# Reordering the opening of a 16-pair attention kernel: zero fills, ramp rows, loads and weight loads

## The diff under test

Zero fills of the operand buffers move from VectorE to GpSimd, so VectorE begins with the ramp of `s`. Half of pair 0's q and k loads and all of pair 1's are issued by ScalarE. The ramp rows of pair 0 are copied from SBUF instead of from DRAM. The turns of `w_sg` are interleaved with pair 0's splits, and two of pair 0's copies go from GpSimd to ScalarE. `w_in` and `w_out` are loaded in four parts, behind v of pairs 2, 4, 6 and 8, and the three small loads (`g_ln`, `w_gate`, `w_local`) behind v of pair 3. Stage 0 stands ahead of the loops, which start at g = 1. The unused `ident_bf` goes.

```diff
+        weights_in = [sem(f"weights_in{u}") for u in range(2)]
...
+        def load_kq(eng, m, heads=(0, 1)):
+            b = m % 2
+            for u in heads:
+                for raw, src in ((k_raw, kf), (q_raw, qf)):
+                    eng.dma_start(raw[b][:, 0:FULL, u, :],
+                                  src[2 * m + u, 0:FULL * P, :].rearrange("(t p) d -> p t d", p=P)).then_inc(kq_in[b], 16)
+
+        def load_kq_tail(eng, m, rows, src):
+            b = m % 2
+            eng.dma_start(k_raw[b][rows, FULL, :, :],
+                          src[2 * m:2 * m + 2, FULL * P:S, :].rearrange("u p d -> p u d")).then_inc(kq_in[b], 16)
...
+            def pass_aug(dst, head, side, cols):
+
+                sp.dma_start(dst.bitcast(F32), aug[head:head + 1, side, :, cols]).then_inc(aug_in[0], 16)
+
+            def load_weights(k):
+                sp.dma_start(win_raw[:, k, :], w_in[k * P:(k + 1) * P, :]).then_inc(weights_in[k % 2], 16)
+                sp.dma_start(wout_raw[:, k, :], w_out[k * P:(k + 1) * P, :]).then_inc(weights_in[k % 2], 16)
...
+            def load_small():
+                with nc.allow_non_contiguous_dma("small"):
+                    sp.dma_start(gcol[:, :], g_ln.rearrange("(k p) -> p k", p=P)).then_inc(misc_in, 16)
+                    sp.dma_start(wgate[:, :, 0:E], w_gate.rearrange("(k p) e -> p k e", p=P)).then_inc(misc_in, 16)
+                    sp.dma_start(wgate[:, :, E:E + 1], w_local.rearrange("(k p) e -> p k e", p=P)).then_inc(misc_in, 16)
...
             sp.dma_start(s_rows[:, :], sf).then_inc(s_in, 16)
-            load_kq(0)
+            load_kq(sp, 0, (0,))
+            load_kq_tail(sp, 0, TOP, kf)
             sp.dma_start(wsg_raw[:, 0:FULL, :],
                          w_sg[0:FULL * P, :].rearrange("(t p) n -> p t n", p=P)).then_inc(w_sg_landed, 16)
             sp.dma_start(wsg_raw[0:LAST, FULL, :], w_sg[FULL * P:S, :]).then_inc(w_sg_landed, 16)
-            load_kq(1)
-            with nc.allow_non_contiguous_dma("small"):
-                sp.dma_start(gcol[:, :], g_ln.rearrange("(k p) -> p k", p=P)).then_inc(misc_in, 16)
-                sp.dma_start(wgate[:, :, 0:E], w_gate.rearrange("(k p) e -> p k e", p=P)).then_inc(misc_in, 16)
-                sp.dma_start(wgate[:, :, E:E + 1], w_local.rearrange("(k p) e -> p k e", p=P)).then_inc(misc_in, 16)
+            sp.wait_ge(consts, 2)
             sp.wait_ge(aug_built, 6)
+
+            pass_aug(k2[1][AUG_ROWS[1], :], 1, 0, slice(0, S))
+            pass_aug(q2[0][AUG_ROWS[0], Q_ALL[0]], 0, 1, slice(0, S))
+            pass_aug(q2[1][AUG_ROWS[1], Q_TAIL[1]], 1, 1, TAIL)
+            pass_aug(q2[1][AUG_ROWS[1], Q_MAIN[1]], 1, 1, MAIN)
             sp.dma_start(aug_k_dram, aug[:, 0, :, :]).then_inc(aug_stored, 16)
             sp.dma_start(aug_q_dram[:, :, BOTH_ALL[0]], aug[:, 1, :, :]).then_inc(aug_stored, 16)
             sp.dma_start(aug_q_dram[:, :, BOTH_TAIL[1]], aug[:, 1, :, TAIL]).then_inc(aug_stored, 16)
-            sp.wait_ge(aug_stored, 48)
-            sp.wait_ge(consts, 2)
-            load_aug(0)
             sp.wait_ge(k2_copied, 1)
-            load_aug_k(0)
+            sp.dma_start(k2[0][AUG_ROWS[0], :].bitcast(F32), aug[0:1, 0, :, :]).then_inc(aug_k_in[0], 16)
             sp.wait_ge(late_sets, 4)
             load_v(0)
-            sp.dma_start(win_raw[:, :, :], w_in.rearrange("(k p) n -> p k n", p=P)).then_inc(w_in_landed, 16)
-            sp.dma_start(wout_raw[:, :, :], w_out.rearrange("(k p) n -> p k n", p=P)).then_inc(w_out_landed, 16)
-            sp.wait_ge(consts, 3)
+            sp.wait_ge(aug_stored, 48)
+            sp.wait_ge(consts, 4)
             for m in range(1, PAIRS):
                 if m >= 2:
                     sp.wait_ge(scored[1][3], m - 1)
                 load_aug(m)
                 if m + 1 < PAIRS and m >= 1:
                     sp.wait_ge(k_turned, m)
-                    load_kq(m + 1)
+                    sp.wait_ge(tails_turned, m)
+                    load_kq(sp, m + 1)
+                    load_kq_tail(sp, m + 1, TOP, kf)
+                    load_kq_tail(sp, m + 1, BOTTOM, qf)
                 sp.wait_ge(k2_copied, m + 1)
                 load_aug_k(m)
                 if m >= 2:
                     sp.wait_ge(av_done[0], m - 1)
                 load_v(m)
+                if m in (2, 4, 6, 8):
+                    load_weights(m // 2 - 1)
+                if m == 3:
+                    load_small()
...
+            def clear_set(first):
+
+                for u in range(2):
+                    if u == 0:
+                        nc.gpsimd.memset(k2[first + 1][TOP, :].bitcast(F32), 0.0)
+                    nc.gpsimd.memset(q2[first + u][:, :].bitcast(F32), 0.0)
+                    zero = nc.gpsimd.memset(q1[first + u][:, Q_ZERO[u]].bitcast(F32), 0.0)
+                    if first == 0 or u == 1:
+                        zero.then_inc(consts, 1)
...
+            clear_set(0)
+            nc.gpsimd.memset(wsg_h[:, FULL, :].bitcast(F32), 0.0)
+            nc.gpsimd.memset(wsg_l[:, FULL, :].bitcast(F32), 0.0).then_inc(consts, 1)
...
+            clear_set(2)
...
-                if n == 0:
-                    pool.wait_ge(w_in_landed, 16)
-                    pool.wait_ge(w_out_landed, 16)
+                if n % 4 == 0:
+                    pool.wait_ge(weights_in[n // 4 % 2], 32 * (n // 8 + 1))
...
+                    if m:
+                        copy_q(m, 0).then_inc(q_copied, 1)
+                        copy_k(k1[c + 1], BOTTOM, k1[c], BOTTOM).then_inc(k1_copied, 1)
...
+            def wsg_high(j):
+                if j == FULL:
+                    act.wait_ge(consts, 3)
+                act.wait_ge(wsg_turned, j + 1)
+                nc.scalar.copy(wsg_h[0:rows_of[j], j, :],
+                               wide_of[j % 2][0:rows_of[j], 0:S]).then_inc(high_done, 1)
+
+            load_kq(act, 0, (1,))
+            load_kq_tail(act, 0, BOTTOM, qf)
+            load_kq(act, 1)
+            load_kq_tail(act, 1, TOP, kf)
+            load_kq_tail(act, 1, BOTTOM, qf)
+
+            split_q(0)
+            split_k(0)
+            wsg_high(0)
+            split_tails(0)
+            wsg_high(1)
+            act.wait_ge(k_high, 1)
+            act.wait_ge(tails_high, 1)
+            nc.scalar.copy(k1[1][BOTTOM, :], k1[0][BOTTOM, :].bitcast(F32)).then_inc(k1_copied, 1)
+            act.wait_ge(consts, 2)
+            nc.scalar.copy(q1[0][OWN[0], Q_ALL[0]], q_flat[OWN[0], BOTH_ALL[0]].bitcast(F32)).then_inc(q_copied, 1)
+            for j in range(2, ST):
+                wsg_high(j)
+            act.wait_ge(aug_stored, 48)
+            for g in range(1, PAIRS + 2):
...
-            for u in range(2):
-                nc.vector.memset(q2[u][:, :].bitcast(F32), 0.0)
-                nc.vector.memset(q1[u][:, Q_ZERO[u]].bitcast(F32), 0.0).then_inc(consts, 1)
-            nc.vector.memset(k2[1][TOP, :].bitcast(F32), 0.0)
-            nc.vector.memset(wsg_h[:, FULL, :].bitcast(F32), 0.0)
-            nc.vector.memset(wsg_l[:, FULL, :].bitcast(F32), 0.0)
...
+                    if m == 0:
+                        dve.wait_ge(consts, 2)
+                    if m == 1:
+                        dve.wait_ge(consts, 4)
...
+            def wsg_low(j):
+                r = rows_of[j]
+                if j == FULL:
+                    dve.wait_ge(consts, 3)
+                dve.wait_ge(high_done, j + 1)
+                nc.vector.tensor_sub(wsg_l[0:r, j, :], wide_of[j % 2][0:r, 0:S],
+                                     wsg_h[0:r, j, :].bitcast(F32)).then_inc(low_done, 1)
...
+            low_q(0, 0)
+            low_q(0, 1)
+            wsg_low(0)
+            low_tails(0)
+            low_k(0)
+            for j in range(1, ST):
+                wsg_low(j)
+            dve.wait_ge(aug_stored, 48)
+            for g in range(1, PAIRS + 3):
...
-                    for u in range(2):
-                        nc.vector.memset(q2[2 + u][:, :].bitcast(F32), 0.0)
-                        nc.vector.memset(q1[2 + u][:, Q_ZERO[u]].bitcast(F32), 0.0)
-                    nc.vector.memset(k2[3][TOP, :].bitcast(F32), 0.0).then_inc(consts, 1)
...
+            def turn_wsg(j):
+                if j == 0:
+                    pe.wait_ge(w_sg_landed, 32)
+                k = rows_of[j]
+                if j >= 2:
+                    pe.wait_ge(low_done, j - 1)
+                for i in range(ST):
+                    r = rows_of[i]
+                    mm = nc.tensor.transpose(wide_of[j % 2][0:k, P * i:P * i + r],
+                                             wsg_raw[0:r, i, P * j:P * j + k], ident[0:r, 0:r])
+                mm.then_inc(wsg_turned, 1)
...
+            pe.wait_ge(pool_own, 4)
+            turn_q(0)
+            turn_k(0)
+            turn_wsg(0)
+            turn_wsg(1)
+            turn_tails(0)
+            for j in range(2, ST):
+                turn_wsg(j)
+            pe.wait_ge(low_done, ST)
+            for g in range(1, PAIRS + 3):
```

(42 more changed lines are left out.)

## The computation

```python
def attention(q, k, v, s):                       # q, k, v: 4 x 8 x 576 x 64, s: 4 x 8 x 576
    scores = q @ k.T / sqrt(64)
    cum = cumsum(maximum(s, 0))
    bias = -(cum[:, None] - cum[None, :])
    scores = where(causal, -1e9, scores + minimum(bias, 0))
    return softmax(scores) @ v

def gated_mlp(x, w_in, g_ln, w_sg, b_sg, w_out): # x: 4 x 576 x 512
    u, v = split(gelu(x @ w_in), 2)
    v = layer_norm(v) * g_ln
    return x + (u * (w_sg @ v + b_sg)) @ w_out   # w_sg mixes the 576 positions ("spatial")

def moe(x, w_gate, w_local, w1, w2):             # 8 experts of 512 x 1024 x 512, one for each token
    return p[e] * (relu(x @ w1[e]) @ w2[e])
```

## Baseline

| | |
|---|---|
| time, median of 3 (lowest to highest) | 812.16 us (811.87 to 814.43) |
| span of the profiled execution | 810.0 us |
| TensorE busy in the span | 754.3 us (93%) |
| chain that ended last | TensorE 90%, VectorE 4%, issue 2%, DMA 1%, ScalarE 1% |
| TensorE busy in 0 to 21.6 us | 8.96 us |
| TensorE busy in 21.6 to 35.0 us | 7.87 of 13.4 us |
| TensorE busy in each later pair stage | 11.40 of 11.40 us (46.8 to 58.2) |
| DMA engines busy in 21.6 to 35.0 us and in 46.8 to 58.2 us | 0.89 and 0.37 |
| issue to landing, median | `w_in` (2,048 KB) 8.9 us, `w_out` (1,024 KB) 11.3 us, one head's q or k (128 KB) 2.5 us, the q tail (32 KB) 2.2 us |

### Profiler output for the unedited kernel

The page is one execution under the profiler, slowest core; times in us unless marked ns, Lnnn a source line. Parts: engine busy times, 40 slices in busy tenths (PEclk is TensorE's granted clock), DMA queues, the critical chain, the costliest instruction groups (busy, mean ns, idle before and its releaser), DMA issues.

```text
span 810.0 us, 15674 instructions
## 1 busy us (share of the span) xinstructions
PE 754.3 (93%) x5035; PEld 651.3 (80%) x5036; DVE 460.7 (57%) x1021; ACT 346.2 (43%) x750; POOL 200.0 (25%) x374
## 2 busy tenths in 40 slices
PE   4699999999799999999999987899999999999992
PEld 2589888888588998987988967688888888887772
DVE  7689999888526435425523547647364564554221
ACT  2477877787433044035134123344334434251110
POOL 4268888654400000000000002111212212212121
PEclk9999999999999999999999999899999999999997
DMA  6724323441000001001001039616345454301010
GB/s 161 231 64 93 89 67 77 93 91 35 17 0 1 2 1 59 0 0 58 0 0 58 2 130 357 246 46 238 108 174 173 166 193 167 120 28 53 18 52 12
DMA packets 80927, 70.45 MB, mean 87 GB/s; under 512 B 61353, under 2 KB 61353, under 8 KB 80843
## 3 DMA queue, kind: packets, MB, share of 16 engines
q1 hardware_dynamic: 76874, 58.52, 23.3%
q0 software_dynamic: 4000, 11.28, 4.1%
HBM read 59.72 MB, written 11.90 MB: 88 GB/s over the span
## 4 chain that ended last, share of the span: by engine, by line
PE 90%; DVE 4%; issue 2%; DMA 1%; ACT 1%; SPq 1%; POOL 0%; POOLq 0%; ACTq 0%; DVEq 0%
PE sbank L1143 28%; PE sbank L1745 11%; PE sbank L1747 10%; PE sbank L1746 10%; PE tbank L780 6%; PE sbank L809 4%; PE sbank L810 3%; PE obank L853 3%; PE obank L780 3%; PE obank L859 2%; PE obank L1191 2%; PE tbank L1730 1%; PE tbank L1770 1%; PE obank L1770 1%; PE obank L864 1%
## 5 line engine op out<-in xcount | busy, mean ns | idle before, releaser
L1541 POOL DMA_INDIRECT out_dram<-y,sid x25 | 25.3, 1011 | 217.0 <-DVE y L1706 213.9
L1530 POOL COPY gid<-slots 128x1 int32 (+1 forms) x25 | 7.3, 293 | 287.9 <-DVE slots L1420 278.0
L1745 PE MATMUL sbank<-w_high,xsT_h 128*128 x184 | 74.8, 406 | 1.9 <-DVE xsT_l L1670 1.7
L1245 DVE TENSOR_TENSOR w_low<-w_low,w_high (+1 forms) x64 | 74.0, 1219 | 0.4 <-ACT w_high L1610 0.4
L1746 PE MATMUL sbank<-w_high,xsT_l 128*128 x184 | 72.5, 394 | 0.0
L1747 PE MATMUL sbank<-w_low,xsT_h 128*128 x184 | 72.4, 394 | 0.0
L584 ACT ACTIVATE probs<-sbank,nmax 128x128 f32<-128x128 f32 (+3 forms) x128 | 67.4, 534 | 11.0 <-DVE nmax L687 10.8
L1745 PE MATMUL sbank<-w_high,hidT_h 128*128 x176 | 70.8, 402 | 0.2
L809 PE MATMUL sbank<-k,q 128*128 128x256 f32 (+1 forms) x192 | 68.7, 370 | 0.9 <-ACT probs L584 0.9
L1610 ACT CAST w_high<-w_low (+1 forms) x64 | 62.3, 1051 | 16.6 <-SPq L1499 16.6
L1747 PE MATMUL sbank<-w_low,hidT_h 128*128 x176 | 68.8, 391 | 0.0
(11 more groups left out here) (253 smaller groups left out, 1948.1 us busy)
## 6 DMA issues: line engine op xcount, KB each, us to landing
w_low<-in_moe_w_dram SPq DMA_DIRECT2D x16, 2048.0 KB, 13.8
k_raw<-in_k_dram SPq DMA_DIRECT2D x32, 128.0 KB, 2.5
q_raw<-in_q_dram SPq DMA_DIRECT2D x32, 128.0 KB, 2.5
v_raw<-in_v_dram SPq DMA_DIRECT2D x32, 128.0 KB, 2.3
x_dram<-x SPq DMA_DIRECT2D x4, 1024.0 KB, 4.4
win_raw<-in_moe_w_in_dram SPq DMA_DIRECT2D x1, 2048.0 KB, 8.9
wsg_raw<-in_moe_w_sg_dram SPq DMA_DIRECT2D x1, 1152.0 KB, 5.9
wout_raw<-in_moe_w_out_dram SPq DMA_DIRECT2D x1, 1024.0 KB, 11.3
```

Of the source, the lines that this page charges most:

```text
L1245: nc.vector.tensor_sub(w, w.bitcast(F32), piece(w_high, high_place, i).bitcast(F32)).then_inc(wlow_done, 1)
L1745: nc.tensor.matmul(dst, xh, wh, start=first, stop=False)
```

## Expected

Two waits were taken to bound the opening, w_sg's split chain and pair 2's load; after 35 us TensorE. Gain 1.2 + 0.3 + 2.6 = 4.1 us, loss about 2.8 us, sum -1.3 us: 810.8 us, range 806.5 to 816.

## Measured

New time over old: 1.0035, so close to no change.

| | before | changed |
|---|---|---|
| median, 17 runs each (lowest to highest) | 812.04 us (809.94 to 814.68) | 814.47 us (810.25 to 818.17) |
| ratio, 95% interval | | 1.0035, [1.002, 1.005] |
| span of the profiled execution | 810.0 us | 812.6 us |

The page of the changed kernel has almost the same busy time of TensorE; the chain that ended last now holds DMA and SyncE's issues (4% each; before, DMA 1%, SyncE 1%).

What follows compares the result with a forecast made beforehand.

Steps and rivals of the forecast that it cites:

- Pair 2's load queues behind 3 MB of weights, and taking them away gives 2.6 us: Ahead of stage 2: TensorE's 3.02 us wait for pair 2's q and k goes; net gain 2.6 us.
- the 0.4 us that were counted for it: Part of pair 2's 3.02 us wait expected back as waits on exponentials the pause had hidden, leaving 2.6 us.
- VectorE's fills, forecast at 0.3 us: In stage 1: VectorE's zero fills go, a gain of 0.3 us.
- The loss in the stages that take weight parts and small loads: 2.8 us: Added issues and bytes make the next q and k late: about 0.5 us four times, plus 0.8 us once.
- The small loads were put at 0.8 us: Three small loads, 1.6 us of issue on SyncE, were to cost about 0.8 us once.
- 0.7 us to spare: Last q tail issued at 55.13 us, landing at 57.3 us, only 0.7 us before TensorE wants it at 58.05 us.
- The weight parts, forecast at 2.0 us: Two more issues at 0.55 us each and 768 KB queued ahead: about 0.5 us late, four times.
- The strongest way to slower: Each 768 KB part holds the queue 3.3 us, stalling TensorE 2 us in four stages; with small loads 817 us; slower: 0.25.
- The opening gains 1.2 us, since VectorE is free sooner and the turns of w_sg come ahead of pair 0's tails: Opening up to 21.6 us: the w_sg split chain ends 1.2 us earlier, at most about 2.
- this sharing: In the opening, w_sg shares the DMA engines with pair 1's loads; named as limiting the gain to about 2 us.
- 32.8 us: Stated end of pair 2's six load issues, which start at 24.67 us and queue behind w_in and w_out.
- without gaps behind 35 us: TensorE was said to work without gaps after 35 us, so gains lie only ahead of that, losses only behind.

## Afterwards

### Why the prediction was wrong

The forecast was 810.8 us, a small gain of 1.3 us; the kernel became 0.35% slower, about 2.8 us (2.6 us between the two traces). The 814.47 us lie inside the range that was given, 806.5 to 816, but the time moved the other way. **The main cause is the order in which SyncE issues its loads.** The kernel's first part goes in stages, one for each pair of heads; stage g begins when TensorE turns q of pair g, and what lies ahead of stage 1 is the opening. In each stage SyncE first waits some microseconds for an attention product (its pause), then loads v of one pair, and behind it q and k of the next pair to be turned. The change put the weight parts and the small loads between this v and the next q and k, and TensorE waited for those q and k in stages 4 to 7: stages 3 to 9 took 84.18 us where they had taken 80.02. That 4.16 us eats the whole gain of 4.03 us in stages 1 and 2. With the small loads alone moved ahead, into SyncE's pause, the ratio to the kernel before fell from 1.0035 to 1.0011, with the weight parts alone moved there to 0.9998, and with both moved, and pair 1's q and k loaded by SyncE behind w_sg, to 0.9981, faster than before.

Between the forecast and the traces lie 3.9 us: 2.7 us in the opening, 1.4 us in stages 3 to 9, and 1.0 us behind them, of which the forecast has nothing, less 1.1 us by which stages 1 and 2 gained more than forecast.

- *Pair 2's load queues behind 3 MB of weights, and taking them away gives 2.6 us.* Right in its mechanism, and under-sized. The wait of 3.02 us went, and 0.51 us came back in stage 2 as a wait on exponentials, near the 0.4 us that were counted for it. Stage 1 took 3.36 us less (VectorE's fills, forecast at 0.3 us, are in it). What the forecast put at nothing is TensorE's clock: after the pause the granted clock had averaged 0.85 in stage 2, now it was 1.00, and TensorE did that stage's work in 10.24 us in place of 11.64; with the new waits taken off, the stage became 0.67 us shorter. With the weights issued at once again, the pause (3.49 us) and the lower clock (0.88) came back. The stage 1 gain is that of one execution: in two of six executions without the pause stage 1 took 11.85 us and not 10.0 (the last section).
- *The loss in the stages that take weight parts and small loads: 2.8 us.* Right in its mechanism, mis-sized: 4.16 us in the trace. The small loads were put at 0.8 us and cost 1.83 us in their stage. Their three issues take 1.6 us, and one of the issues behind them took 1.38 us there in place of 0.5, so the last q tail left 8.6 us behind v, where the kernel before had 5.6 to 6.5 us and the forecast counted 0.7 us to spare. The weight parts, forecast at 2.0 us, cost 1.7 us in this trace and 2.4 and 2.8 us in two others that kept them in that place, 0 to 1.1 us each; moved away, they gave back 3.0 us by the times, give or take 1.6 us. The rest, 0.65 us, is stage 6, to which nothing was added. The strongest way to slower named this path, with 2 us in each of four stages, and over-stated it.
- *The opening gains 1.2 us, since VectorE is free sooner and the turns of w_sg come ahead of pair 0's tails.* This is the step that failed. VectorE was indeed free earlier, and finished the ramp at 9.3 us instead of 10.4, but the opening was then held elsewhere, and stage 1 began 1.51 us later. Two things did it. First, the first turn of w_sg, which had come at 12.98 us behind VectorE's work, now waited for w_sg itself, which landed at 13.17 us instead of 11.37: nothing was gained, and 0.24 us lost. Pair 1's 576 KB went through the DMA engines beside w_sg; the forecast had named this sharing as a bound and then not charged it. With these loads behind w_sg, it landed at 11.3 to 12.0 us in three executions, with them beside it at 11.8 to 13.2 us in four, so the sharing is likely to be the reason and not proved. The Trainium skill, in "DMA: Bandwidth & Descriptors", section "Issuing engines are not separate DMA queues", says that transfers run on the same 16 DMA engines and interleave whichever engine started them. These traces agree as far as they go: from its last issue w_sg took 8.1 to 9.5 us to land with pair 1 beside it and 7.6 to 8.3 us with pair 1 behind it. Second, the chain from the first turn of w_sg to stage 1, five steps of turning and splitting that go round three engines, took 9.9 us in place of 8.6, in each of six executions with this order: the other 1.27 us. Pair 0's tails, copies and k are split between its steps there, which makes 0.8 us of it: with the tails put first, and pair 1's loads behind w_sg, the chain took 9.1 us; the remaining 0.4 us is open. Stage 1 then began at 20.42 us, 1.2 us ahead of the kernel before: the forecast gain was there to be had, but not in the order that the change gives. The 1.51 us are those of one execution; in three others with the same opening stage 1 began 0.1 to 1.2 us later than before, by the moment at which w_sg landed.

Two readings of the prediction don't hold, though nothing hangs on them. The six issues of pair 2 end at 33.46 us; 32.8 us is the end of the fifth. And TensorE was not without gaps behind 35 us: 37.5 us of idle time lie there, all but 0.03 us of it from 184 us on, behind stage 14.

One part of the loss stays open: stage 6 of the changed kernel took 12.06 us although nothing was added to its issues. Its last q tail left as long behind v as before (5.6 us) but took 3.8 us to land, where this load took 2.1 to 3.3 us in the kernel before. In other runs that stage took 11.4 to 11.8 us; what made the load late is open.

### What to carry to other kernels

Where one engine issues all loads in one order, read for each load how long before its use it lands; here the next pair's q and k had some 0.7 us to spare, so what was put ahead of them in that order cost up to its own issue time and a little more (1.83 us for 1.6 us of issues), while the same load put into the issuing engine's pause, a few microseconds earlier, cost between nothing and 0.6 us. Moving a large load away from one wait is only half of the edit: the other half is the place where the pieces go. And before counting on an engine's freed time at a kernel's start, ask what the chain waits for next; here it was a load's landing and the order of small splits.

### What the runs showed that was not expected

- An issue can hold its engine for long. ScalarE's fifth of six loads for pair 1 took 3.81 us to issue while w_sg was being loaded, where such an issue mostly took 0.6 us in later stages, and its activation table load (1.28 us) came only behind the last issue, at 9.65 us. SyncE's issue of the same load behind w_sg took 2.0 to 3.7 us. With those six loads taken from ScalarE, its table load ran at 2.64 us, while ScalarE had nothing else to do.
- TensorE came to its full speed at different moments in like executions, and stage 1 took 10.0 or 11.9 us by that. Two kernels whose program is the same up to late in stage 2 show it: pair 1's loads behind w_sg, with and without the small loads and weight parts in SyncE's pause. With them there, the last score products of stage 1, 288 columns wide, took 0.29 to 0.30 us each and stage 1 10.01 us; without, 0.44 us and 11.84 us. They follow one another at 0.13 and 0.24 us, which for 288 columns is about the upper and the lower of the two levels (2.4 and 1.2 GHz). The granted clock doesn't show it: it reads 1.00 in stage 1 of both traces. One row of each timeline, in that order:

```profile
31.47 0.30 PE L863 MATMUL sbank<-k,q 128*128 128x288 f32 x1
```

```profile
32.59 0.44 PE L864 MATMUL sbank<-k,q 128*128 128x288 f32 x1
```

  The Trainium skill, in "TensorE: Matmul & The Clock Gate", says under "What's actually happening" that the moment of the rise is run-variable. These traces agree: 1.8 us of stage 1 hung on it, as much as each of the edits studied here. A single trace of such an opening can't size an edit of a microsecond.
